# Two activations of the layer norm moved into one step, and the convolution taps and sigmoids regrouped

**Profile.** How to read it: one execution, slowest core, us unless ns; L and a number is a source line. 1 busy time by engine, 2 the same in 40 slices (tenths; PEclk the granted TensorE clock), 3 DMA queues, 4 the chain that set the end, 5 groups by cost and what they waited for, 6 DMA issues and landing times.

```text
span 423.2 us, 6828 instructions
## 1 busy us (share of the span) xinstructions
PE 417.9 (99%) x2626; PEld 353.7 (84%) x2626; DVE 282.2 (67%) x451; ACT 187.0 (44%) x354; POOL 213.1 (50%) x139
## 2 busy tenths in 40 slices
PE   8999999999999999999999999999999999999997
PEld 7888888788888888889898988888888888888886
DVE  5658989759345579968667742627888869669400
ACT  2355842584213357456844432263226252624212
POOL 3553431443885396877787792466555337300000
PEclk9999999999999999999999999999999999999999
DMA  7997701430420231232332333313221221002022
GB/s 245 361 318 254 230 4 34 139 124 7 149 99 13 89 101 50 70 130 100 101 101 99 101 105 124 118 50 102 99 96 34 83 95 41 0 2 100 0 101 99
DMA packets 14863, 44.09 MB, mean 104 GB/s; under 512 B 1904, under 2 KB 2160, under 8 KB 14832
## 3 DMA queue, kind: packets, MB, share of 16 engines
q1 hardware_dynamic: 14832, 43.67, 30.7%
HBM read 40.52 MB, written 3.15 MB: 103 GB/s over the span
## 4 chain that ended last, share of the span: by engine, by line
PE 96%; DMA 2%; SPq 1%; DVE 1%; ACT 0%; issue 0%
PE ps L732 11%; PE ps L734 10%; PE ps L733 10%; PE ps L661 7%; PE ps L669 7%; PE ps L662 7%; PE ps L676 3%; PE ps L674 3%; PE ps L675 3%; PE ps L568 3%; PE ps L840 3%; PE ps L839 3%; PE ps L838 3%; PE ps L816 3%; PE ps L530 3%; PE ps L817 3%
## 5 line engine op out<-in xcount | busy, mean ns | idle before, releaser
L985 ACT ACTIVATE hh<-ps 128x512 fp32r<-128x512 f32 x32 | 18.9, 601 | 89.3 <-PE ps L669 89.3
L1446 DVE SCALAR_TENSOR_TENSOR xT<-u_pad,cw,xT 128x768 f32<-128x768 f32 (+2 forms) x48 | 55.9, 1236 | 0.0
L1362 DVE SCALAR_TENSOR_TENSOR hl<-ps,hh 128x512 fp32r<-128x512 f32 x32 | 21.7, 688 | 48.3 <-ACT hh L985 48.3
L1599 POOL TENSOR_TENSOR w2l_b<-raw_b,w2h_b 128x1024 fp32r<-128x1024 f32 x12 | 32.8, 2733 | 32.9 <-ACT w2h_b L947 32.9
L1599 POOL TENSOR_TENSOR w2l_a<-raw_a,w2h_a 128x1024 fp32r<-128x1024 f32 x12 | 30.5, 2542 | 27.3 <-ACT w2h_a L947 23.8
L732 PE MATMUL ps<-hh,w2h_b 128*128 128x512 f32 x96 | 38.1, 397 | 0.1
L732 PE MATMUL ps<-hh,w2h_a 128*128 128x512 f32 x96 | 37.9, 395 | 0.1
L734 PE MATMUL ps<-hh,w2l_b 128*128 128x512 f32 x96 | 38.0, 395 | 0.0
L733 PE MATMUL ps<-hl,w2h_b 128*128 128x512 f32 x96 | 37.9, 395 | 0.0
L734 PE MATMUL ps<-hh,w2l_a 128*128 128x512 f32 x96 | 37.5, 391 | 0.0
L733 PE MATMUL ps<-hl,w2h_a 128*128 128x512 f32 x96 | 37.5, 390 | 0.0
(11 more groups left out here) (252 smaller groups left out, 1190.0 us busy)
## 6 DMA issues: line engine op xcount, KB each, us to landing
raw_a<-in_mlp SPq DMA_DIRECT2D x25, 512.0 KB, 3.6
raw_b<-in_mlp SPq DMA_DIRECT2D x23, 512.0 KB, 3.5
chunks<-in_qkv SPq DMA_DIRECT2D x12, 512.0 KB, 6.8
chunks<-in_qkv SPq DMA_DIRECT2D x22, 256.0 KB, 6.0
out<-out_sb SPq DMA_DIRECT2D x11, 256.0 KB, 2.0
raw_a<-in_val SPq DMA_DIRECT2D x2, 512.0 KB, 3.7
raw_b<-in_out SPq DMA_DIRECT2D x2, 512.0 KB, 4.8
seq_c<-const_seq SPq DMA_DIRECT2D x1, 768.0 KB, 8.2
```

What stands on the lines that cost most here:

```text
L985: nc.scalar.activation(hh[:, slot, j], ps[j][:, :], ACT.Relu).then_inc(s_hh, 1)
L1362: stt(hl[:, slot, j], ps[j][:, :], 0.0, hh[:, slot, j].bitcast(F32), ALU.max, ALU.subtract).then_inc(s_hl, 1)
L1446: stt(xT[:, b, r, tok], u_pad[b][:, r, PAD - d + tok.start:PAD - d + tok.stop], cw[:, K - 1 - d, r:r + 1], xT[:, b, r, tok], ALU.mult, ALU ...
L1599: tt(lo, raw_, hi.bitcast(F32), ALU.subtract).then_inc(s_w2l, 1)
```

**Timings so far.**

| | us |
|---|---|
| median of 3 runs | 425.16 (424.89 to 425.36) |
| the profiled execution | 424.89, span 423.2 |
| TensorE busy | 417.9 (99%) |
| VectorE busy | 282.2 (67%) |
| GpSimd busy | 213.1 (50%) |
| ScalarE busy | 187.0 (44%) |

**Reference program.**

```python
def _moe_ref(x, w_ch1, w_ch2):           # x: (2, 768, 512)
    X = np.fft.fft(np.fft.fft(x, axis=1), axis=2)
    u = x + np.real(X)
    mu = np.mean(u, axis=-1, keepdims=True)
    var = np.mean((u - mu) ** 2, axis=-1, keepdims=True)
    un = (u - mu) / np.sqrt(var + 1e-06)
    ch = np.maximum(un @ w_ch1, 0.0) @ w_ch2      # 512 -> 2048 -> 512
    return u + ch

def _moe2_ref(x, w_val, conv_w, w_out):
    gate_pre = sum(conv_w[k] * xp[:, k:k + S, :] for k in range(5))   # xp: 4 zero rows ahead
    gate = 1.0 / (1.0 + np.exp(-gate_pre))
    return (gate * (x @ w_val)) @ w_out
```

**Change tried.** The Ln and the Exp of batch 1 were issued in ScalarE's steps 8 and 9 (`FIRST7` is 8); both are now issued in step 7, ahead of `seven_hi` of step 8. For batch 0 nothing moves. The sigmoids of batch 0 are issued one step earlier (19 and 21 instead of 20 and 22). On VectorE, the low part of block 0's `x3` moves from step 16 to step 17, beside that of block 1; batch 0's taps, eight pairs of instructions, go from 1, 2, 2, 2, 1 in steps 17 to 21 to 2, 2, 2, 2 in steps 17 to 20; the eight pairs of the next piece go from 3 and 5 to 4 and 4 in steps 21 and 22.

```diff
-            def logarithm(b):
+            def inverse_root(b):
+
                 act.wait_ge(s_ve, 2 * (b + 1))
                 nc.scalar.activation(ln_tmp[b][:, 2], ln_tmp[b][:, 1], ACT.Ln).then_inc(s_ln, 1)
-
-            def inverse_root(b):
                 act.wait_ge(s_ln, b + 1)
                 nc.scalar.activation(rstd[:, b], ln_tmp[b][:, 2], ACT.Exp, scale=-0.5).then_inc(s_sd, 1)
...
                     squares_hi(1)
-                    logarithm(0)
                     inverse_root(0)
                 if after and seven(after.m):
-                    if st.m == FIRST7:
-                        logarithm(1)
-                    if st.m == FIRST7 + 1:
+                    if st.m == FIRST7 - 1:
                         inverse_root(1)
                     if st.m == FIRST7 + 2:
                         x3_hi(0)
...
-                if st.m in (20, 22):
+                if st.m in (19, 21):
                     for r in range(2):
-                        sigmoid(0, st.m - 20 + r)
+                        sigmoid(0, st.m - 19 + r)
...
-            BATCH0_TAPS = {17: (0,), 18: (1, 2), 19: (3, 4), 20: (5, 6), 21: (7,)}
-            PIECE2_TAPS = {21: (0, 1, 2), 22: (3, 4, 5, 6, 7)}
...
-                if st.m in (16, 17):
-                    x3_lo(st.m - 16)
-                for i in BATCH0_TAPS.get(st.m, ()):
-                    taps(0, 2 * (i // (K - 1)), i % (K - 1) + 1)
-                for i in PIECE2_TAPS.get(st.m, ()):
-                    taps(1, 2 * (i // (K - 1)), i % (K - 1) + 1)
+                if st.m == 17:
+                    x3_lo(0)
+                    x3_lo(1)
+                if 17 <= st.m < 21:
+                    for i in (0, 1):
+                        two, d = divmod(2 * (st.m - 17) + i, K - 1)
+                        taps(0, 2 * two, d + 1)
+                if st.m in (21, 22):
+                    for d in range(1, K):
+                        taps(1, 2 * (st.m - 21), d)
```

**Forecast.** TensorE, busy 99% of the span, was taken to bound the kernel. The sum was 425.2 + 2.2 (step 8) + 0.3 (step 17's delay of step 19's low part) = 427.7 us, range 426.3 to 429.0.

**Outcome.** Run time went up by 0.55%.

The changed kernel took 427.54 us (median of 5 runs, 427.39 to 428.16) against 425.36 us for the kernel before in runs on the same chip: ratio 1.0055, 95% interval 1.0042 to 1.0068. It is 0.55% slower. The forecast was 427.7 us. The profiled execution of the changed kernel took 427.97 us, that of the kernel before 424.89.

The account below looks back on a forecast made before the run.

Parts of the forecast that it names:

- a loss of 2.2 us at step 8: TensorE's first output product of step 8 delayed behind the late scaling: about 2.2 us lost, 3.3 if L1355 stays slow.
- 0.3 us at step 20: TensorE stalls 0 to 1 us for the low part of step 19's hidden values; counted as 0.3 us.
- TensorE bounds the kernel, so nothing could be won: Whole kernel: TensorE busy 99% of the span, so shortening ScalarE or VectorE work gains nothing; faster given chance 0.03.
- The price of the pair: ScalarE, step 7: Ln and Exp with table loads take 4.3 us, so L921 starts some 3.5 us late.
- The way from L921 to TensorE: Step 7 queues: late L921 delays L1355 to about 187.8 and the scaling from 188.09 to about 190.3 us.
- the scaling had no slack: Step 8: TensorE's first output product starts at 188.92 us, right behind the scaling, so its delay is lost.
- What is given back on the way: VectorE's L1355, with GpSimd now idle, should take 1.1 instead of 2.15 us, giving 1 us back.
- Nothing came back in steps 8 and 9: Steps 8 and 9 lose the activations, but TensorE did not wait for them there, so no time returns.
- Step 17 of VectorE: 2.3 us of low parts and 2 to 4 us of taps move ahead; end shifts from 297.6 to 302 to 304.5.

**Why the prediction was right.**

The forecast was 427.7 us with a loss of 2.2 us at step 8 and 0.3 us at step 20; the kernel took 427.54, 0.55% (1.8 to 2.9 us) more than before, and the trace shows 1.98 and 0.51 us.

**The main cause, and the number that shows it.** Ln and Exp of batch 1 were put ahead of the Relu of step 8's first quarter (L921). That Relu came 3.53 us late, and through VectorE's queue TensorE came 1.98 us late. With that move alone the kernel took 427.91 us against 425.63 (ratio 1.0051, 1.0037 to 1.0065). With the same two activations in the same step but behind the Relus it took 425.69 (ratio 1.0000, 0.9991 to 1.0009). So neither the work nor its bunching in one step costs anything here; standing ahead of an instruction that others wait for costs 2 us.

**TensorE bounds the kernel, so nothing could be won.** Right. TensorE was busy 417.9 of 423.2 us, and the order of its instructions is untouched. The changed kernel only added waits to it: 1.6 us for the scaling of block 0's output, 0.3 us for a low part of step 19's hidden values, 0.2 us for one of step 8's.

**The price of the pair.** Forecast 4.3 us and L921 3.5 us late. Measured: two table loads of 1.28 us and two activations of 0.85, from 181.65 to 185.85, where L921 starts; with the 0.58 us that this run was late before the change, that is 3.53 us. The two table loads were read off the trace of the kernel before, where Ln had one and Exp had one also in step 5, in which they stood back to back. The Trainium skill ("ScalarE: Activation LUTs", Table sets: the hidden batching unit) says that `ln(x)` then `exp(x)` takes one load, since one set holds both. This trace differs, with a load of 1.28 us ahead of each, and the measurement decides. By that rule, as an estimate with the trace's 1.28 us, L921 would have been 1.28 us less late.

**The way from L921 to TensorE.** L921 is followed by VectorE's L1349 to L1353 (the first quarter's low part and two sums), ScalarE's L924 (the Relu of the other three quarters), VectorE's L1355 (their low part), the weight sums of step 10 and only then the scaling of block 0's finished output by `rstd` (L1378), which TensorE's first output product of step 8 needs. Forecast: L1355 at 187.8, scaling at about 190.3, 2.2 us lost. Measured on the clock of before, with the 0.58 us taken off: 187.73 and 190.07, 1.98 us lost. With the scaling put ahead of the weight sums, TensorE started those products 0.43 us behind the one ahead of them instead of 1.90: the scaling was what it waited for. The kernel still took 427.79 us against 425.50, because the weight sums, and with them GpSimd's low parts, now came late.

The forecast said that the scaling had no slack, since the output product starts right behind it. That is right, and the kernel before already waited there a little, although its trace names no wait. Its TensorE at step 8's output products, then at step 9's:

```profile
188.51 0.28 PE L676 MATMUL ps<-cen_l,w1h_b 128*128 128x256 f32 x1
...
193.76 0.28 PE L676 MATMUL ps<-cen_l,s_h 128*128 128x256 f32 x1
193.88 0.40 PE L732 MATMUL ps<-hh,w2h_a 128*128 128x512 f32 x1
```

The product of 188.51 us is followed by the first output product at 188.92, 0.41 us later, where the same place of step 9 shows 0.12 us. About 0.3 us of waiting for the scaling were there before the change.

**What is given back on the way.** Of 3.5 us at L921, 2.0 reach TensorE. Some 0.36 us are absorbed ahead of L1353, where VectorE waited for TensorE before. The rest is L1355: 2.15 us before, 0.96 now. It stood beside a GpSimd subtraction that ran from 183.49 to 185.89; started later, it runs alone. The forecast had this term at 1.0 us; it was 1.19. The two delays that were traced show a threshold and not a share: with Ln alone ahead of L921, in one run, that Relu was 1.37 us late and nothing was lost (the scaling 0.04 us late). The first 1.4 us were free, the next 2.16 us cost 1.9.

**Nothing came back in steps 8 and 9.** Right: with the activations gone from steps 8 and 9, ScalarE's idle time ahead of the Relu L921 of step 9 rose from 0.18 to 2.36 us, and TensorE did not start anything earlier.

**Step 17 of VectorE.** Forecast: low parts and one more pair of taps move into this step, so that its list ends at 302 to 304.5 instead of 297.6 (the forecast's own terms, 2.3 us and 2 to 4 us, give 301.9 to 303.9), TensorE needs the low part at about 304.5, 0 to 1 us lost, counted as 0.3. Measured on the clock of before, with the 2.58 us taken off by which TensorE is late by then: it ends at 303.9 and costs 0.51 us, of which the trace calls 0.26 a wait and the rest is the distance that a restart of TensorE shows. With that half of the change alone: ratio 1.0010 (1.0001 to 1.0019). With block 0's low part back in step 16, the wait was gone, in one run. It takes 2.3 us alone, but three low parts in a row took 9.0 us where two took 4.6, and GpSimd's subtraction beside them (`w2l_a`) stretched from 3.11 to 4.17 us, while that of step 16 (`w2l_b`), which the low part left, fell from 4.18 to 2.42. That the two engines held each other up there is read from these durations.

**What was mis-sized.** Two small terms, in opposite directions: 2.2 for 1.98 us, and 0.3 for 0.51. In the latter the restart of TensorE was left out. That the sum of 2.5 us agrees with the traces to 0.01 us is luck; the two terms by themselves are each some 0.2 us off.

**To carry to other kernels.**

In a kernel bound by one engine, the position of an instruction in another engine's list can matter more than its duration: 4.3 us of ScalarE work cost 2 us ahead of the Relu that others waited for and nothing behind it. Before moving work ahead of an instruction, follow that instruction through all queues to the first wait of the bounding engine, and look how much slack stands at the end: here 0.41 us between two products of TensorE, where the next step shows 0.12, said that there was none. A fix that reorders one queue can move the wait to what came ahead of it: here the scaling put first made the weight sums late, and with them GpSimd.

**What the runs showed of the hardware.**

How much a VectorE instruction with two inputs in SBUF takes depended on when it started beside a GpSimd subtraction. L1355 took 0.96 us with no overlap, 1.18 us started 0.37 us ahead of the end of GpSimd's L1599, 2.14 us started 1.34 us ahead of it, and 2.15 us at 1.33 us. The subtraction of the last case, in the kernel before:

```profile
183.49 2.40 POOL L1599 TENSOR_TENSOR w2l_a<-raw_a,w2h_a 128x1024 fp32r<-128x1024 f32 x1
```

In each of these overlapping cases L1355 ends 0.8 us behind the end of GpSimd's instruction, which is nearly its whole own duration: it looks held, not slowed. The other steps of block 1 bear this out: wherever L1355 started while L1599 ran, in the kernel before and in the changed one, it took 1.11 to 2.63 us and ended 0.80 to 0.83 us behind it. The Trainium skill ("SBUF — State Buffer", Who interferes with whom) calls the port pair shared by the two engines an exclusive lock for such pairs of instructions, where the second to start waits for the first to finish. The trace agrees to within 0.15 us: by that rule, as an estimate from the trace's durations, L1355 would take 1.33 + 0.96 = 2.29 us, and it took 2.15. A delayed instruction is sometimes shorter, then; of the first 1.4 us of delay this gave back 0.97, and the 0.36 us ahead of L1353 nearly all of the rest.

A table load took 1.28 us, and the activation started 0.01 us behind its end. Back to back, Ln and Exp had one each in every kernel here.
